# Extra matmuls on TensorE at the joins of attention, bilinear part and experts

### What does this kernel compute?

```python
# attention with a bias from a small MLP over relative position: B, H, S, D = 4, 8, 576, 64
x = (psi_rel / psi_i)[..., None]
bias = np.maximum(x @ w1 + b1, 0.0) @ w2              # S x S x H, hidden 32
scores = scale * np.matmul(q, k.transpose(0, 1, 3, 2)) + bias.transpose(2, 0, 1)[None]
attn = softmax(scores)                                # rows: exp(s - max) / (sum + 1e-9)
x = (attn @ v).transpose(0, 2, 1, 3).reshape(2304, 512)
# bilinear part: d_model 512, d_ff 1024
x = ((x @ moe_w1) * (x @ moe_w2)) @ moe_w3 @ moe_w_out
# experts: 8, top 1
logits = x @ w_gate
e_idx = argmax(logits); gate_w = softmax(logits)[e_idx]; eom = sigmoid(x @ w_output_gate)
for e in range(8):
    mask = e_idx == e
    out[mask] = gate_w * eom[mask, e] * (np.maximum(x[mask] @ w1[e], 0) @ w2[e])
```

### What does the change do?

A helper issues matmuls whose results nobody reads, into PSUM banks that are free at that place. It is called in six places: ahead of the fourth step of the bias stage (11 matmuls of w2n with 128 columns of the table dist), at the end of attention (4 matmuls of the identity with itself), at the start of the bilinear part (3), ahead of (20) and behind (2) the turning of the first token block, and at the start of the expert stage (11). Two waits are added that make the banks free to write.

```diff
--- before.py
+++ after.py
@@ -67,6 +67,12 @@


     eng.sem_inc(passed, 1)
+
+
+def keep_busy(pe, bank, x, y, times):
+
+    for _ in range(times):
+        pe.matmul(bank, x, y, start=True, stop=True)


 class Chip:
@@ -334,6 +340,9 @@
                 last = pe.matmul(psT[k * U:(k + 1) * U, 0, 0:1], w2n[:, :], b1c[:, :], start=True, stop=True)
             last.then_inc(shift_mm, 1)
             for step in range(STEPS):
+                if step == 3:
+
+                    keep_busy(pe, psO[0:U, 1, 0:P], w2n[:, :], dist[:, 0:P], 11)
                 if step < NM:
                     bias_rows(step)
                 mt, quarter = timed_at(step)
@@ -865,6 +874,9 @@
                     pe.wait_ge(ptA_ok, PAIRS * QT)
                     pe.wait_ge(ptB_ok, PAIRS * QT)
                 mix(PAIRS - 1, 1, 1, MIX[qt][2])
+
+            pe.wait_ge(biased, PAIRS * QT * 2)
+            keep_busy(pe, psS[:, 1, 512:512 + P], a.ident[:, :], a.ident[:, :], 4)


 def load_w_tile(sp, a, f):
@@ -1280,6 +1292,7 @@
                 pe.matmul(psAll, R.ones[:, :], R.run[:, :, NT - 1], start=True, stop=True).then_inc(r_mm, 1)
                 part(ch, 1, 3, ALL)
                 part(ch, 2, 0, ALL)
+            keep_busy(pe, pairs[1][:, 1, 0:P], a.ident[:, :], a.ident[:, :], 3)
             chunk(0, first=True)
             with pe.Fori(1, NCH - 1) as ch:
                 chunk(ch)
@@ -1293,7 +1306,11 @@
             pe.wait_ge(booked, 1)
             a.blocks = blocks_of(a, pe, 0, 2)
             pe.wait_ge(x2_ok, NT - 1)
+
+            pe.wait_ge(prod_ok, KF * NCH)
+            keep_busy(pe, a.psS[:, 1, 512:512 + P], a.ident[:, :], a.ident[:, :], 20)
             turn_x(pe, a, 0)
+            keep_busy(pe, a.psS[:, 1, 512:512 + P], a.ident[:, :], a.ident[:, :], 2)


 def routing_tensors(a, sb):
@@ -1584,6 +1601,8 @@
                     with pe.If(start + 1 < stop):
                         with pe.Fori(start + 1, stop) as b:
                             run_block(b, k, e)
+
+            keep_busy(pe, psS[:, 1, 512:512 + P], a.ident[:, :], a.ident[:, :], 11)
             expert(0, 0, True, a.blocks)
             expert(1, 1, True)
             with pe.Fori(1, NE // 2 - 1) as m:
```

### Where does the old version spend its time?

The page is one execution under the profiler, slowest core; times in us unless marked ns, Lnnn a source line. Parts: engine busy times, 40 slices in busy tenths (PEclk is TensorE's granted clock), DMA queues, the critical chain, the costliest instruction groups (busy, mean ns, idle before and its releaser), DMA issues. The chain is left out here.

```text
span 971.5 us, 19598 instructions
## 1 busy us (share of the span) xinstructions
PE 926.5 (95%) x7064; PEld 745.7 (77%) x7065; DVE 457.2 (47%) x1079; ACT 451.7 (46%) x894; POOL 302.3 (31%) x361
## 2 busy tenths in 40 slices
PE   4999889999999998999999999999599999999995
PEld 1555566666666668999999999998487877788874
DVE  6988667877878765402021111125645115511132
ACT  6767567777777763312121212124245235522242
POOL 0000157777777773202020202020212222212221
PEclk8999999999999999999999999999799999999998
DMA  6753643635436223000000000130465216611110
GB/s 205 227 182 117 178 101 92 179 88 155 104 88 182 53 57 109 23 33 1 33 0 32 0 32 0 64 143 22 179 243 174 84 34 206 212 43 43 43 38 23
DMA packets 109829, 92.87 MB, mean 96 GB/s; under 512 B 66685, under 2 KB 84223, under 8 KB 109760
## 3 DMA queue, kind: packets, MB, share of 16 engines
q1 hardware_dynamic: 106240, 81.19, 27.4%
q0 software_dynamic: 3520, 10.75, 3.2%
HBM read 71.58 MB, written 21.12 MB: 95 GB/s over the span
## 5 line engine op out<-in xcount | busy, mean ns | idle before, releaser
L1264 PE MATMUL psS<-mid,big 128*128 128x384 f32 x1152 | 202.5, 336 | 1.9 <-ACT big L1011 1.9
L1264 PEld LDWEIGHTS psS<-mid,big 128*128 128x128 f32 x1152 | 201.2, 189 | 2.1 <-DVE mid L1078 2.1
L556 POOL TENSOR_TENSOR prob<-t,rinv 128x576 f32<-128x576 f32 x128 | 144.1, 1147 | 177.7 <-DVE rinv L672 177.7
L995 POOL TENSOR_TENSOR hlo<-prod,hhi 128x384 fp32r<-128x384 f32 x48 | 49.2, 1024 | 236.9 <-ACT hhi L1028 236.9
L583 ACT ACTIVATE t<-t,tmin 128x576 f32<-128x576 f32 x144 | 110.3, 767 | 1.7 <-DVE tmin L649 1.6
L649 DVE CUSTOM_DVE_ANT_1 t<-psS,bias_t 128x576 f32<-128x576 f32 x144 | 104.3, 761 | 13.8 <-PE psS L716 9.2
L1510 DVE TENSOR_TENSOR htl<-psTO,hth 128x512 fp32r<-128x512 f32 x42 | 29.0, 690 | 145.4 <-ACT hth L1463 145.4
L1091 DVE TENSOR_TENSOR prod<-left,psS 128x384 f32<-128x384 f32 x48 | 26.6, 554 | 150.2 <-PE psS L1264 149.3
L716 PE MATMUL psS<-k,q 64*128 64x288 f32 x512 | 79.9, 430 | 0.1
L775 PE MATMUL psTO<-pt,vraw 128*64 128x320 f32 (+1 forms) x512 | 79.3, 421 | 0.6 <-ACT xT L598 0.6
L1028 ACT ACTIVATE hhi<-prod 128x384 fp32r<-128x384 f32 x48 | 25.2, 525 | 108.3 <-DVE prod L1091 108.3
(11 more groups left out here) (221 smaller groups left out, 1755.5 us busy)
## 6 DMA issues: line engine op xcount, KB each, us to landing
xT<-in_moe_w SPq DMA_DIRECT2D x56, 512.0 KB, 5.7
bias_scratch<-bias_t SPq DMA_DIRECT2D x12, 886.5 KB, 4.7
qraw<-in_q SPq DMA_DIRECT2D x64, 128.0 KB, 2.4
bias_t<-bias_scratch SPq DMA_DIRECT2D x16, 288.0 KB, 3.2
x_scratch<-x SPq DMA_DIRECT2D x18, 256.0 KB, 2.0
kraw<-in_k SPq DMA_DIRECT2D x32, 128.0 KB, 2.3
vraw<-in_v SPq DMA_DIRECT2D x32, 128.0 KB, 2.2
bias_t<-bias_scratch SPq DMA_DIRECT2D x16, 256.0 KB, 4.8
```

The source lines that it names most:

```text
L556: pool.tensor_tensor(prob[:, w, e * S:(e + 1) * S], t[:, w, e, :], rinv[:, w, e:e + 1].broadcast_to([P, S]), ALU.mult).then_inc(normed, 1)
L995: pool.tensor_tensor(hlo[:, f, :], prod[:, f % 2, :], hhi[:, f, :].bitcast(F32), ALU.subtract).then_inc(h_lo, 1)
L1264: end = pe.matmul(o, w[:, i, k, f * P:(f + 1) * P], x[:, k, :], start=(z == 0), stop=(z == len(ops) - 1))
```

### How fast was the old version?

| | |
|---|---|
| median of 3 runs | 975.59 us |
| the profiled execution's own time | 973.35 us |
| its span | 971.5 us |
| TensorE busy | 926.5 us (95%) |
| VectorE, ScalarE, GpSimd busy | 457.2, 451.7, 302.3 us |
| mean granted TensorE clock | 0.985 of full speed |
| slices (of 40, 24.3 us each) with PEclk below 9 tenths | the 1st (8), the 29th (7), the 40th (8) |

### What was predicted before the run?

TensorE, slowed by low clock after waits, was taken to bound the bilinear part; before the experts and in the bias stage mostly ScalarE. Sum 1.4 - 0.2 + 0.2 + 0 = 1.4 to 1.5 us: 974.1 us, range 972.6 to 975.5.

### Faster or slower?

The kernel needs nearly the same time, 0.37% more.

The changed kernel takes 977.82 us (median of 12 runs, 975.48 to 980.82), the kernel before 974.31 us in the same comparison (12 runs, 970.67 to 977.0). The ratio is 1.0037 with a 95% interval of 1.0022 to 1.0052: it is slower by 3.5 us between the medians. A ratio here takes in all executions and is not the quotient of the two medians. One kernel's executions spread over 5 to 6 us, so one profiled execution shows a mechanism but not its mean. The changed kernel's profiled execution took 977.8 us with a span of 976.0 us.

What follows compares the result with a forecast made beforehand.

Steps and rivals of the forecast that it cites:

- the count for the experts: Before the experts: turning of x wins 0.5 us, two fills behind it may give that back; counted 0.2 us gain.
- its own 0.24 us: Estimated time of one fill at the join; seven were to fit mostly into TensorE's 1.91 us wait.
- The join of attention and bilinear part: Head of the bilinear part: with the clock kept up the first unit ends near 375.2 us, gaining 1.4 us.
- the delay of the join: End of attention: the four fills ahead of the block's end may hold the join back 0.2 us.
- The bias stage: Fourth step: faster steps only lengthen the 0.84 us wait for ScalarE, which was busy all along; counted 0.
- The slow case: Bias fills move slow clock behind 26.66 us (1.7 us), block-end fills delay 0.5 us, joins stay slow: 977.8 us; chance 0.07.

### Why was the prediction wrong?

The prediction was 974.1 us, a gain of 1.4 to 1.5 us, in a range of 972.6 to 975.5. The changed kernel took 977.82 us against 974.31 for the kernel before in the same comparison (median of 12 runs each): 3.5 us more, ratio 1.0037 (1.0022 to 1.0052).

**The main cause** is the 20 fills ahead of the turning of the first token block. TensorE used to wait there for the gather, and the expert stage opens for all engines only when TensorE leaves the bilinear block. In the profiled execution the fills took 6.33 us and began 1.67 us after TensorE's last useful matmul, so the turning began 7.80 us behind the token list instead of 5.44: the wait of 5.48 us was filled past its end. The expert stage opened 9.47 us behind the list instead of 7.18, so in the profiled executions this delay is 2.29 us, of 3.5 us between the medians. With the 20 taken out and the other five calls kept, the kernel took 974.0 us (ratio to before 0.9998, 0.9982 to 1.0015); with eight in their place, which end before the gather lands, 974.05 us (1.0004); with forty 982.13 us (1.0072, 1.0046 to 1.0097), the turning 6.6 us later than before and the time 6.6 us longer. The 20 fills alone, without the other five calls, gave 1.002 (0.9998 to 1.0041), which is not clear by itself; that they are needed for the loss is shown by taking them out.

**The step that failed** is the count for the experts. The prediction said that raising the clock there wins 0.5 us in the turning, that the two fills behind it may give that back, and counted 0.2 us of gain. Its sum has no term for a delay of this block's end; in its place the traces show 2.29 us of delay. It never set the 20 fills against the wait that they fill. By its own 0.24 us they take 4.8 us, which seems to fit into 5.48, but two things were missing. TensorE begins no fill for 1.67 us behind the list's matmuls, and the sum with it is 6.5 us: 1.0 past the wait even at full clock. And the 0.24 us holds at high clock only (22 records, that is 11 fills, took 2.69 us); at low clock a fill is 0.46 us (5.04 us for the same 11), and the 20 did run into low clock: a mean of 0.57 at 684 to 688 us in the changed kernel, which made them 6.33 us, and 7.65 us in the kernel that had them alone. In the changed kernel the fills began at full clock at 683.20 us and it fell under them at 684.5, with TensorE at work; where they stood alone it had fallen at 682.4, ahead of the first of them at 683.07.

**What was right there, and what was not.** The prediction said that behind the turning the clock is not the limit, as TensorE waits for ScalarE and that for weights. Up to that wait this held: in the changed kernel the first eight matmuls of the expert stage did run at full clock, and TensorE then stood 3.10 us for ScalarE, which waited for weights, against 0.95 us before. Behind the wait it did not hold: the clock was at 0.50 at 704 to 708 us where before it was full, and from the end of the wait to the first result of a block it took 11.89 us instead of 9.53. In all, the first block of the experts took 3.74 us longer in this execution. A low stretch stood at the end of this wait or right behind it in the four kernels that waited 2.20 us or more, and in none of the four that waited 1.76 us or less. That this loss comes from the 20 is not shown: with them taken out the first result of a block came 23.05 us behind the stage's start against 23.34 with them and 19.60 before, and with forty 21.27. The three kernels without any fill near this place have 19.60 to 20.00 us, the five with some 20.27 to 23.34; with one trace of each, whether the fills there make the weights late stays open.

**The join of attention and bilinear part.** The prediction had the first unit end near 375.2 us, for a gain of 1.4 us, less 0.2 for the delay of the join. In the trace it ended at 375.30, but this nearness is chance: that trace reached the join 0.89 us earlier than the one before. From the first cast on 1.05 us were won (6.06 us instead of 7.11) instead of 1.4, and the four fills ahead of the block's end cost 0.60 us instead of 0.2, which leaves 0.45. The larger miss is that the low stretch was taken for a fixed part of the kernel. Two kernels without fills at this place, one with the 20 alone and one with the bias stage's 11 alone, had none and took 6.06 and 6.07 us. The delay stood in all five traces with these fills (1.44 us from the last eviction to the first cast, against 0.83 to 0.84 in the three without), and none of the five had the low stretch; but of the three without fills only one had it. With these seven fills alone the kernel took 972.95 us against 975.5, ratio 0.9985 (0.9965 to 1.0005): a gain is likely but is not shown.

**The bias stage.** The prediction counted 0. With its 11 fills alone the ratio is 1.0003 (0.9986 to 1.0021), which agrees. The path to it was not as told: in the changed kernel the low stretch moved from 17 to 24 us to 19 to 26 us, and the stage took 1.0 us longer; in the kernel with these 11 alone it was gone, and the stage took 1.1 us less, so low clock there seems to cost something. A kernel without them (the seven of the join alone) took 100.09 us where before had 99.27, with low clock for 10 us instead of 7.

**The slow case** that the prediction named had the time, 977.8 us, by chance, as its reason was another: low clock moved in the bias stage and delayed block ends. The bias stage's fills alone cost nothing that can be measured. The prediction gave the fills ahead of both block ends 0.5 us of delay; at the second block end it was 2.29 us.

**What stays open.** The delay of the expert stage is 2.29 us, or 1.46 against the kernel with the 20 taken out, where the medians differ by 3.5 and 3.8 us. The two profiled executions differ by 4.5 us: 1.34 were won ahead of the list, 2.29 lost by the delay and 3.74 in the experts' first block; 0.2 came back behind the last result. How often that last loss comes, and whether the fills bring it about, one trace of each kernel does not tell. More fills in low clock, as the 7.65 us show, can add to the delay in other executions. The two fills behind the turning and the eleven at the start of the expert stage were not run alone. With the 20 taken out the stage still opened 0.83 us later than before, with the two at low clock (1.06 us).

### What carries over to other kernels?

Work that fills a wait of TensorE must be set against that wait with the time at low clock and with the gap ahead of it, and must end before what is waited for; where a block's end waits for TensorE, every us past it delays all engines. Count the delay of such a fill in full and its gain only in the share of executions in which the clock falls there, and look at the traces of several kernels or executions before a low stretch is booked as something to win. A higher clock wins nothing where the next wait, here for weights, swallows it.

### What did the runs show that was not expected?

The places of low clock differ from trace to trace. At the join of attention and bilinear part, of three traces of kernels without fills there one shows it and two do not; in attention a low stretch began at 126 us in the kernel before, at 114 us in the changed one, and one of 10 us (126 to 136) stood in the kernel with the bias stage's fills alone. The Trainium skill, "TensorE: Matmul & The Clock Gate", section "Part 1: The HAM clock gate (the "warmup" mystery)", says that the chip's look at activity is free-running and does not restart with a kernel, so that one kernel sees its slow matmuls in different numbers from run to run; these traces, one of each kernel, are in line with it. In 31 runs of the kernel before, the mean granted clock was 0.977 to 0.985, so the amount of low clock did differ between executions of one kernel.

The clock also fell with TensorE at work: before, TensorE stood 1.91 us, from 368.65 to 370.57, worked again, and only then, from about 372 us on, was at 1.2 GHz.

A matmul of a 128x128 identity with itself in f32 took 0.24 us at 2.4 GHz and 0.46 us at 1.2 GHz (11 of them in 2.69 and 5.04 us). The matmuls ahead of the turning began 1.67 to 1.71 us after the last one of the token list in each kernel that had them, and the profile shows nothing that TensorE waited for. At this place the kernel reads two block counts into TensorE's registers; what of the time that takes was not measured.

A higher clock did not make the kernel faster: the mean granted clock was 0.986 to 0.994 in the 12 runs of the changed kernel, above all 31 runs of the kernel before.
